# Attention with a chunked state: the order of mask work and preparing work on VectorE and ScalarE

### Which function is being tuned?

```python
def _attn_ref(q, k, v, a_re, a_im):
    mag = np.sqrt(a_re * a_re + a_im * a_im)
    scale = np.minimum(mag, 0.999) / (mag + 1e-06)
    a_re_n, a_im_n = (a_re * scale, a_im * scale)
    for t in range(S):
        ar, ai = (a_re_n[:, :, t, :, None], a_im_n[:, :, t, :, None])
        new_re = ar * S_re - ai * S_im
        new_im = ar * S_im + ai * S_re
        kv = np.einsum('bhd,bhe->bhde', k[:, :, t], v[:, :, t])
        S_re, S_im = (new_re + kv, new_im)
        y[:, :, t] = np.einsum('bhd,bhde->bhe', q[:, :, t], S_re)

def reference(**kwargs):
    attn_out = _attn_ref(**attn_kwargs)
    x = np.ascontiguousarray(attn_out.transpose(0, 2, 1, 3)).reshape(B * S, H * D)
    x = _moe_ref(x=x, **moe_kwargs)     
    return _moe2_ref(x=x, **moe2_kwargs)
```

### What does the change do?

In step 0, VectorE does all 8 units ahead of the masks instead of 4 ahead and 4 behind. In steps 16 to 19 (the next to last chunk) VectorE's units before and behind the masks go from (4, 4), (0, 6), (0, 4), (0, 4) to (8, 0), (6, 0), (4, 2), (0, 2); ScalarE's units before and behind the key copies go from (2, 0), (2, 8), (0, 6), (0, 6) to (7, 0), (5, 2), (0, 0), (0, 0). The three transfers that ScalarE issues for the last chunk move from behind the key copies of step 19 to ahead of those of step 18. The units themselves and their order stay.

```diff
@@ ScalarE
+            ahead = dict(zip(range(STEPS - 2 * B, STEPS - B), ((7, 0, 0, 0), (5, 0, 2, 0), (0, 0, 0, 0), (0, 0, 0, 0))))
             for s in range(STEPS):
-                first, second, third, fourth = ((2, 0, 0, 0), (2, 3, 5, 0), (0, 2, 2, 2), (0, 2, 4, 0))[s % B]
+                first, second, third, fourth = ahead.get(s, ((2, 0, 0, 0), (2, 3, 5, 0), (0, 2, 2, 2), (0, 2, 4, 0))[s % B])
                 if s < STEPS - B:
                     fill(first)
+                    if s == STEPS - B - 2:
+                        act.wait_ge(ev("rows_ready"), B * (NC - 2))
+                        act.wait_ge(ev("products"), 4 * (2 * (NC - 1)) + 4)
+                        for dst, src in blocks_of(NC - 1, 0, 3)[:SHARED]:
+                            act.dma_start(dst, src).then_inc(ev("packed0"), 16)
                     take_keys(s, 0)
                     take_keys(s, 1)
                     fill(second)
-                if s == STEPS - B - 1:
-                    act.wait_ge(ev("rows_ready"), B * (NC - 2))
-                    act.wait_ge(ev("products"), 4 * (2 * (NC - 1)) + 4)
-                    for dst, src in blocks_of(NC - 1, 0, 3)[:SHARED]:
-                        act.dma_start(dst, src).then_inc(ev("packed0"), 16)
...
@@ VectorE
+            ahead = {0: (8, 0, 0)}
+            ahead.update(zip(range(STEPS - 2 * B, STEPS - B), ((8, 0, 0), (6, 0, 0), (4, 0, 2), (0, 2, 0))))
+
             for s in range(STEPS):
-                first, second, third = ((4, 0, 4), (0, 4, 2), (0, 2, 2), (0, 4, 0))[s % B]
+                first, second, third = ahead.get(s, ((4, 0, 4), (0, 4, 2), (0, 2, 2), (0, 4, 0))[s % B])
```

### What does the profiler show before the change?

One profiled execution on the slowest core, in us unless ns is written; L12 is line 12 of the kernel. 1 busy time (PEld: TensorE's weight loads), 2 busy tenths in 40 slices (PEclk: granted clock), 3 DMA queues, 4 the chain that ended last, 5 costly groups with the idle time before them and its releaser, 6 DMA issues.

```text
span 828.3 us, 13963 instructions
## 1 busy us (share of the span) xinstructions
PE 717.0 (87%) x4958; PEld 540.0 (65%) x4958; DVE 462.6 (56%) x1202; ACT 313.0 (38%) x583; POOL 217.1 (26%) x278
## 2 busy tenths in 40 slices
PE   0078979888986329999999999999999999999997
PEld 0067879878976225656666666666667777777875
DVE  6979999999964784666666666642224300000000
ACT  7888897979612001121212121212222222222221
POOL 1254575656070010111111111112623210000000
PEclk9997999999988557999999999999999999999999
DMA  9294868667472050505151414254337999999891
GB/s 335 49 281 113 259 157 281 147 220 172 158 171 59 1 182 1 181 30 181 32 178 42 169 61 150 81 206 135 131 112 248 329 394 338 330 323 316 305 311 34
DMA packets 93096, 149.17 MB, mean 180 GB/s; under 512 B 21781, under 2 KB 70577, under 8 KB 92272
## 3 DMA queue, kind: packets, MB, share of 16 engines
q1 hardware_dynamic: 65584, 116.12, 41.6%
q0 software_dynamic: 11328, 23.80, 9.8%
q10 hardware_dynamic: 16128, 8.52, 3.6%
HBM read 112.58 MB, written 19.93 MB: 160 GB/s over the span
## 4 chain that ended last, share of the span: by engine, by line
PE 63%; DVE 22%; DMA 5%; issue 5%; ACT 3%; SPq 1%; ACTq 1%; DVEq 0%; POOLq 0%
PE bank L1001 16%; PE bank L1014 15%; PE bank L1119 9%; PE bank L1128 8%; DMA arena<-sorted 3%; PE bank L952 3%; DVE arena L1204 3%; PE bank L884 3%; DVE arena L1236 2%; DVE arena L1288 2%; PE bank L1038 2%; DVE arena L1274 2%; DVE arena L1220 1%; DVE arena L1210 1%; PE bank L990 1%
## 5 line engine op out<-in xcount | busy, mean ns | idle before, releaser
L1001 PE MATMUL bank<-arena 128*128 128x384 f32 x384 | 139.5, 508 | 0.7 <-ACT arena L724 0.7
L1014 PE MATMUL bank<-arena 128*128 128x384 f32 x384 | 137.3, 494 | 0.0
L884 PE MATMUL bank<-arena 96*128 96x224 f32 (+1 forms) x384 | 90.7, 401 | 17.5 <-DVE arena L1288 7.8
L1001 PEld LDWEIGHTS bank<-arena 128*128 128x128 f32 x384 | 70.2, 194 | 42.2 <-issue 5.9
L1119 PEld LDWEIGHTS bank<-arena 128*128 128x128 f32 x816 | 94.1, 192 | 5.0 <-ACT arena L791 0.5
L884 PEld LDWEIGHTS bank<-arena 96*128 96x128 f32 x384 | 80.8, 230 | 22.4 <-issue 15.9
L1119 PE MATMUL bank<-arena 128*128 128x128 f32 x816 | 94.7, 275 | 0.3 <-ACT arena L791 0.3
L1700 DVE SCALAR_TENSOR_TENSOR arena<-bank,arena 128x384 f32<-128x384 f32 x17 | 10.5, 617 | 149.4 <-PE bank L1128 149.4
L1128 PE MATMUL bank<-arena 128*128 128x384 f32 x272 | 93.4, 486 | 0.0
L429 POOL DMA_DIRECT2D arena<-arena x129 | 71.5, 568 | 80.6 <-DVE arena L1236 78.0
L1014 PEld LDWEIGHTS bank<-arena 128*128 128x128 f32 x384 | 68.0, 190 | 34.2
(11 more groups left out here) (276 smaller groups left out, 1084.4 us busy)
## 6 DMA issues: line engine op xcount, KB each, us to landing
arena<-in_moe_w SPq DMA_DIRECT2D x50, 1536.0 KB, 7.9
arena<-arena POOLq DMA_DIRECT2D x47, 144.0 KB, 3.4
arena<-arena SPq DMA_DIRECT2D x46, 144.0 KB, 3.5
arena<-in_v SPq DMA_DIRECT2D x6, 1024.0 KB, 9.2
arena<-in_a_re SPq DMA_DIRECT2D x12, 384.0 KB, 4.0
arena<-in_a_im SPq DMA_DIRECT2D x12, 384.0 KB, 5.1
arena<-in_q SPq DMA_DIRECT2D x12, 384.0 KB, 5.8
arena<-in_k SPq DMA_DIRECT2D x12, 384.0 KB, 6.5
```

Source lines behind the costliest of these rows:

```text
L884: mm = pe.matmul(bank[i][:, to:to + width], keys[p][0:SD, j * KW + e * P:j * KW + (e + 1) * P], queries[p][0:SD, from_:from_ + width], sta ...
L1001: mm = pe.matmul(pP[f % 2][:, 0:CAP], w1_sb[p][:, kt * FF + f * P:kt * FF + (f + 1) * P], xeT[p][:, kt * CAP:(kt + 1) * CAP], start=(kt == ...
L1014: mm = pe.matmul((pY, pKV)[m % 2][:, 0:DM], hT[p][:, f * CAP + t * P:f * CAP + (t + 1) * P], w2_sb[p][:, f * DM:(f + 1) * DM], start=(f == ...
```

### What were the times without the change?

| | |
|---|---|
| median of 3 runs | 829.61 us (828.38 to 830.53) |
| profiled execution, its own time | 830.04 us |
| its span in the trace | 828.3 us |
| TensorE busy | 717.0 us, 87% of the span |
| VectorE busy | 462.6 us, 56% |
| ScalarE busy | 313.0 us, 38% |
| GpSimd busy | 217.1 us, 26% |

### What happened to the run time?

Slower: a run takes 1.2% more time than it did.

| | before | after |
|---|---|---|
| median of 6 runs | 829.0 us (826.22 to 831.51) | 838.95 us (836.26 to 842.68) |
| ratio to before | | 1.012, 95% interval 1.0093 to 1.0146 |
| span of the profiled execution | 828.3 us | 836.6 us |
| first instruction of the search (VectorE) | 263.93 us | 272.98 us |

The kernel is 10 us slower. In the two traces, whose spans differ by 8.3 us, the loss lies in the attention: the search starts 9.05 us later, and what follows takes about as long as before (564.4 and 563.6 us). The lines read here count one to four higher after the change (L884 is now L885, L1288 is L1289, L1308 is L1309, L1236 is L1237); the transfers that ScalarE issues move from L701 to L699.

The account below looks back on a forecast made before the run. Up to about 264 us VectorE and then TensorE were taken to set the end. The terms, 2 us at the head and 3 for the tail, summed to +5 us: 834.5 us, range 829.0 to 839.5.

Parts of the forecast that it names:

- chain: In the attention: masks feed the key copy on ScalarE, then next scores, outer product and rows; no size of its own.
- nothing left to do: Head, VectorE: no work remains while step 1's scores and step 0's outer product are awaited; no separate size.
- the first state sum comes 2 us later: Head, VectorE: step 0's masks come about 2 us later, the sum likewise, with no slack behind; +2 us.
- the idle time: Head, VectorE: 2.53 us idle before the first masks, which the phase work now fills.
- gain little because they meet GpSimd's log steps: Next to last chunk: phases move into GpSimd's 3.31 us of log steps, rows of both engines stretch; little gain expected.
- the products still end near 229.1 us: Next to last chunk: the first half's products end near 229.1, and only then come the third step's masks.
- 8.2 us to the last rows: Next to last chunk, TensorE: time from the end of the last step's scores to the last rows, 226.3 to 234.5.
- cut to 3: Tail: the sum gave 243.7 against 237.84 for the last chunk's scores; 3 us of loss was taken.
- the 1 to 2 us that the prediction names: Tail: loss of about 1 to 2 us remaining if the phases gain 3 to 4 us.
- The strongest way to the other side: Head and tail: operands land 3.3 us earlier, rows keep up, idle 2.53 us won; 823.8 us; chance of faster 0.15.
- a later end of the attention passes on in full: Behind the attention: all that follows starts from the last logits, so any shift of its end reaches the total whole.

### Why was the prediction right, and where its sizes were off?

The main cause of the 10 us: VectorE's masks release the key copies, and these the next scores, the outer product and the rows. Before, that round trip over ScalarE and TensorE ran while VectorE prepared the next chunk. With the preparing work in front, the round trip starts later and comes to lie on the path. VectorE's order is enough for it: with only its units of step 0 moved the kernel took 832.95 us (+4.4), with only its units of steps 16 and 17 moved 837.58 (+8.5). With ScalarE's part moved too, steps 16 and 17 alone took 838.26 us (+9.7) and steps 18 and 19 alone 832.52 (+4.0); the whole change takes 838.95 (+10).

Two things come with the late masks, and their shares were not separated by a run. Where the preparing work meets GpSimd's log steps both engines are held up; in the traces this costs VectorE 1.2 us in step 0 and, net, 1.2 us in step 16 (2.6 more on a phase, 1.5 less on a state update that no longer meets them). And TensorE works at about half pace behind the pauses (5.93 us for step 1's scores, which took 3.1 before).

The forecast was +5 us and the loss is twice that; 838.95 us lies 0.55 us below the upper end of the range. Direction and chain were foreseen, the sizes were not.

- For step 0 the prediction said that VectorE awaits the round trip with nothing left to do, and that the first state sum comes 2 us later with no slack behind it: right in kind, and the term that was mis-sized. The sum came 5.8 us later, and 5.0 of that reached the next to last chunk in the trace; step 0 alone cost 4.4 us in time. (Over all traces the sum starts at 59.82 to 61.54 us without this part of the change and at 64.57 to 66.09 with it.) Two things were left out. The phase work that should fill the idle time starts only at 52.21 us, after ScalarE's angles, and its first scan took 3.00 us instead of 1.77 beside GpSimd's log steps, so that the masks ended 3.1 us later; and step 1's scores, now behind a pause, took 5.93 us instead of about 3.1.
- That VectorE has nothing to do meanwhile is, as far as the traces tell, not the cost. With four more units put into the wait the idle time ahead of step 1's masks vanished, and the kernel still took 833.38 us (+4.8): ScalarE's waves stand behind the late key copies, and VectorE waited for those instead.
- For the next to last chunk the prediction said that the phases, moved ahead of the masks of steps 16 and 17, gain little because they meet GpSimd's log steps, and that the products still end near 229.1 us. That was too kind, and it gave the late masks of these two steps no price. The tensor_scalar and scalar_tensor_tensor of the first phase took 1.85 and 2.31 us instead of 0.56 and 0.96, and GpSimd's two log steps 5.02 instead of 3.31, where before the meeting had cost one state update 2.02 instead of 0.55. With it came 1.71 and 1.34 us of waiting for copies that stand behind ScalarE's waves. Counted from the tangents, the products started 2.8 us later, not at the same time.
- The Trainium skill, SBUF — State Buffer, "Who interferes with whom", says that a VectorE instruction in a two-port mode or with two SBUF inputs contends with a GpSimd instruction that reads SBUF, and that the ports they share are an exclusive lock. The trace agrees, by the durations in the point above.
- The prediction then added up, behind the products, ScalarE's three transfers, key copies, scores and 8.2 us to the last rows: confirmed nearly term by term. From the last product at 236.55 us the trace has 2.15 for the transfers with their waits, 0.6 for the copy, 3.27 for the scores and 7.5 to the last rows, and the last chunk's scores start at 250.07 with no wait for packed operands. That sum had come out at +5.9 us and was cut to 3 in case the phases gained 3 to 4; they did not gain. (Nor would that have left the 1 to 2 us that the prediction names: 5.9 less 3 to 4 is 1.9 to 2.9.) The trace has 2.8 + 4.4 = 7.2 us up to those scores, of which the last chunk gave back 3.2, since TensorE no longer paused ahead of it: 4.0 net. That this is near 3 is partly luck, as the prediction had not counted on the 3.2.
- The strongest way to the other side, that the operands land earlier and the rows keep up, did not occur in any part: in the change the rows did not keep up, and with steps 16 and 17 alone the products themselves came 10 us later.
- That a later end of the attention passes on in full held: in the traces the search starts 9.05 us later and what follows takes 0.8 us less.
- Which part matters most depends on the company. With step 0 and steps 18 and 19 changed the kernel took 836.41 us (+7.3), so steps 16 and 17 add about 2.7 us to them, which is not clear of the noise, though they lose 9.7 alone. VectorE's part of steps 16 and 17 alone gave +8.5, so VectorE's order makes most of that; the share of ScalarE's order was not settled.
- TensorE's low clock goes with the longer pauses: with steps 16 and 17 alone it stood idle 6.25 us and the granted clock of the next 12.4 us was 0.50. How much of the time hangs on it was not settled. Spare products in that pause left 4.13 us of it and the clock fell again, but only for 5.8 us; in the trace the search then came 2.1 us earlier, counted from the tangents, while the median of four runs showed no gain (838.82 us).

### What carries over to other kernels?

Before work is moved ahead of a short instruction, look at who waits for that instruction: masks of 1.3 us release some 6.4 us of TensorE's work here (scores, outer product and rows of a step at full pace, 239.33 to 245.76 us after the change). In this loop over several engines it paid that the busiest engine hands on its results first and prepares behind them; filling its idle time was worth nothing where what it hands on came later. Losses of parts that delay the same thing need not add (4.4, 9.7 and 4.0 us singly, 10 together): undo a part in the company of the others before it is given a price.

### What did the runs show of the hardware that was not expected?

- At the head the trace gives a granted clock of 1.00 from 58.3 to 64.1 us, while step 1's scores took 5.93 us, the pace of stretches at 0.50 (6.08 us busy for the same 16 instructions) and not that of others at 1.00 (3.27 us). DMA traffic does not explain it: before, the same scores ran in 3.1 us at a DMA share of 1.00. With step 0 alone changed, the trace does give 0.65 for these scores, which took 4.95 us. The Trainium skill, TensorE: Matmul & The Clock Gate, "Seeing it yourself", warns that the trace's records of the clock have been seen to be unreliable. These rows of after agree with that (start and end, length, busy time and instructions of the five engines, granted clock, DMA share, GB/s):

```profile
58.30:61.50 3.20, 3.15 (x9) 2.89 (x10) 0.00 (x0) 3.17 (x5) 1.15 (x1) 1.00 1.05 431
61.50:64.10 2.60, 2.60 (x9) 2.37 (x8) 0.69 (x1) 0.24 (x1) 0.67 (x1) 1.00 0.98 402
```

- A tensor_tensor_scan is held up by GpSimd's tensor_tensor as well: at the head it started 1.95 us after the first of GpSimd's two and took 3.00 us instead of 1.77, ending 1.64 us after GpSimd did (53.57 us). In step 16 the scan started 0.17 us ahead of GpSimd's two and took its 1.77 us.
